# Squares of |a|² of the later frames on VectorE, no state products in block 0, and another order of calls

## The diff under test

Four things change. The two squares of `a_re` and `a_im` of parts 2 and 3 (the second and third frame) are made by VectorE as products of a tile with itself, where ScalarE made them as activations. The products of q with the state are left out for block 0 of frame 0, where the state is zero. Three waits are added (`rotate`, `state`, `shift_state` wait for TensorE's reads, and `add_group` for the rotation). All three lists of calls are in another order. Which engine copies which tile out of PSUM stays as it was.

```diff
-            def squares(n):                                   # ScalarE
-                act.wait_ge(a_dma[n], 32)
-                A(part(lr, n), part(th, n), ACT.Square)
-                A(part(t1, n), part(aa, n), ACT.Square).then_inc(squared_later, 1)
+            def re_im_squares(n):                             # VectorE
+                dve.wait_ge(a_dma[n], 32)
+                TT(part(lr, n), part(th, n), part(th, n), ALU.mult)
+                TT(part(t1, n), part(aa, n), part(aa, n), ALU.mult).then_inc(squared_by_dve, 1)
...
@@ TensorE, apply_group
+                first = f == 0 and j == 0
                 for i in range(G4):
                     for r in ROW_HALVES:
-                        MM(YB[...], lhsT=sc[...], rhs=values(f, g, i), start=True, stop=False)
-                    for r in ROW_HALVES:
+                        x = MM(YB[...], lhsT=sc[...], rhs=values(f, g, i), start=True, stop=first)
+                    for r in ROW_HALVES if not first else ():
                         x = MM(YB[...], lhsT=qT[...], rhs=w[...], start=False, stop=True)
...
@@ ScalarE's list, its first part
             angle(0)
             angle(1)
-            squares(2)
+            logs(2)
             exps(0, 0)
+            sin_cos(0, 0)
+            inverses(2)
             exps(0, 1)
-            sin_cos(0, 0)
+            correction(2)
+            angle(2)
             sin_cos(0, 1)
-            logs(2)
-            inverses(2)
             q_evacuate(0, 2)
-            correction(2)
-            squares(3)
+            logs(3)
...
@@ VectorE's list, its first part, after the change
             re_square(0)
             re_square(1)
             abs_square(0)
             abs_square(1)
+            re_im_squares(2)
+            squared_sum(2)
             tangent(0)
             clip_log(0)
             clip_log(1)
             correct_log(0)
             tangent(1)
             correct_log(1)
+            re_im_squares(3)
             phase(0, 0)
+            squared_sum(3)
             scale(0, 0)
             phase(0, 1)
             rotate(0, 0)
             rotate(0, 1)
             rotate(0, 2)
             rotate(0, 3)
             k_evacuate(0, 0)
             q_evacuate(0, 0)
             clip_log(2)
             tangent(2)
             k_evacuate(0, 1)
...
@@ TensorE's list, its first part
             L_sums(0, 0)
-            L_sums(0, 1)
             Th_sums(0, 0)
             Th_sums(0, 1)
+            L_sums(0, 1)
             transpose_group(0, 0)
+            add_group(0, 0)
+            add_group(0, 1)
             transpose_group(0, 1)
             score_group(0, 0)
             transpose_group(0, 2)
             score_group(0, 1)
             apply_group(0, 0)
-            add_group(0, 0)
-            transpose_group(0, 3)
-            score_group(0, 2)
-            add_group(0, 1)
-            apply_group(0, 1)
...
```

More of the change, by code:

```diff
@@ L519, in _ @@
             q_evacuate(0, 4)
-            exps(1, 0)
+            exps(1, 1)
             q_evacuate(0, 5)
-            y_evacuate(0, 0)
-            exps(1, 1)
-            logs(3)
+            inverses(3)
+            y_evacuate(0, 1)
             q_evacuate(0, 6)
+            correction(3)
             sin_cos(1, 0)
+            y_evacuate(0, 2)
             q_evacuate(0, 7)
-            y_evacuate(0, 1)
-            inverses(3)
+            angle(3)
+            q_evacuate(1, 0)
             k_evacuate(1, 0)
-            q_evacuate(1, 0)
@@ L532, in _ @@
-            correction(3)
-            y_evacuate(0, 2)
+            sin_cos(1, 1)
+            exps(2, 0)
+            k_evacuate(1, 1)
             q_evacuate(1, 1)
-            k_evacuate(1, 1)
-            sin_cos(1, 1)
+            y_evacuate(0, 3)
+            exps(2, 1)
             k_evacuate(1, 2)
-            y_evacuate(0, 3)
             q_evacuate(1, 2)
-            angle(3)
-            exps(2, 0)
-            y_evacuate(1, 0)
             q_evacuate(1, 3)
             k_evacuate(1, 3)
-            exps(2, 1)
@@ L546, in _ @@
             k_evacuate(1, 4)
             q_evacuate(1, 4)
+            y_evacuate(1, 0)
             k_evacuate(1, 5)
             q_evacuate(1, 5)
+            sin_cos(2, 0)
+            k_evacuate(1, 6)
+            xT_evacuate(0)
             y_evacuate(1, 1)
-            sin_cos(2, 0)
+            xT_evacuate(1)
             q_evacuate(1, 6)
-            k_evacuate(1, 6)
+            sin_cos(2, 1)
+            q_evacuate(1, 7)
             k_evacuate(1, 7)
-            q_evacuate(1, 7)
+            xT_evacuate(2)
@@ L750, in k_evacuate, with y_evacuate, xT_evacuate @@
                 dve.tensor_copy(kT[:, g % 2, :], TRK[0:DP, :]).then_inc(k_out, 1)
-            def first_q_evacuate(g):
-                dve.wait_ge(transposed, g + 1)
-                dve.tensor_copy(qT[:, g, :], TRQ[0:DP, :]).then_inc(q_out, 1)
+            def y_evacuate(f, u):
+                dve.wait_ge(applied, QT_FREE + 8 * f + (2 * u + 2))
+                dve.tensor_copy(rows(f, u // 2, u % 2), YB[:, 0:UW]).then_inc(y_out, 1)
+            def xT_evacuate(t):
+                dve.wait_ge(xT_made, t + 1)
+                dve.wait_ge(logits_made, XT_FREE + t + 1 - 2)
+                dve.tensor_copy(xT[:, t % 2, :], XB[:, 0:DM]).then_inc(xT_out, 1)
             def mask_scores(f, g):
@@ L766, in state @@
                 dve.wait_ge(added, ROT_FREE + 8 * f + (2 * u + 2))
+                if f >= 1 and u < 2:
+                    dve.wait_ge(applied, QT_FREE + 8 * (f - 1) + (2 * u + 6))
                 TT(dst[:, c], UB[0:DP, 0:UW], src[:, c], ALU.add).then_inc(state_out, 1)
@@ L778, in _ @@
             re_square(0)
+            re_square(1)
             abs_square(0)
-            re_square(1)
             abs_square(1)
+            re_im_squares(2)
+            squared_sum(2)
             tangent(0)
-            tangent(1)
             clip_log(0)
@@ L786, in _ @@
             correct_log(0)
+            tangent(1)
             correct_log(1)
-            squared_sum(2)
+            re_im_squares(3)
             phase(0, 0)
+            squared_sum(3)
             scale(0, 0)
             phase(0, 1)
-            scale(0, 1)
             rotate(0, 0)
             rotate(0, 1)
+            rotate(0, 2)
+            rotate(0, 3)
             k_evacuate(0, 0)
-            first_q_evacuate(0)
-            rotate(0, 2)
+            q_evacuate(0, 0)
+            clip_log(2)
@@ L798, in _ @@
+            tangent(2)
             k_evacuate(0, 1)
-            first_q_evacuate(1)
+            q_evacuate(0, 1)
             mask_scores(0, 0)
[L801 to L807, removed]
             correct_log(2)
             state(0, 0)
+            mask_scores(0, 1)
+            scale(0, 1)
+            k_evacuate(0, 2)
+            state(0, 1)
@@ L810, in _ @@
+            rotate(0, 4)
+            rotate(0, 5)
+            k_evacuate(0, 3)
             mask_scores(0, 2)
+            rotate(0, 6)
+            state(0, 2)
+            rotate(0, 7)
+            carry_angle(1, 0)
             k_evacuate(0, 4)
[L812 to L815, removed]
             mask_scores(0, 3)
-            carry_angle(1, 0)
+            scale(1, 0)
             k_evacuate(0, 5)
-            scale(1, 0)
+            mask_scores(0, 4)
@@ L820, in _ @@
             phase(1, 0)
-            rotate(0, 7)
+            clip_log(3)
             k_evacuate(0, 6)
+            mask_scores(0, 5)
+            tangent(3)
             carry_angle(1, 1)
-            mask_scores(0, 4)
-            mask_scores(0, 5)
-            state(0, 2)
+            k_evacuate(0, 7)
+            mask_scores(0, 6)
             rotate(1, 0)
-            rotate(1, 1)
-            k_evacuate(0, 7)
             phase(1, 1)
             hop_factors(1)
-            rotate(1, 2)
@@ L833, in _ @@
[L833 to L840, removed]
+            correct_log(3)
+            shift_state(0, 0)
+            state(0, 3)
+            rotate(1, 1)
+            mask_scores(0, 7)
+            shift_state(0, 1)
+            state(1, 0)
+            rotate(1, 2)
             rotate(1, 3)
+            scale(1, 1)
@@ L842, in _ @@
             mask_scores(1, 0)
+            carry_angle(2, 0)
             mask_scores(1, 1)
-            scale(1, 1)
-            state(1, 0)
             rotate(1, 4)
+            state(1, 1)
+            phase(2, 0)
+            scale(2, 0)
+            rotate(1, 5)
+            carry_angle(2, 1)
+            rotate(1, 6)
             mask_scores(1, 2)
[L848 to L851, removed]
             mask_scores(1, 3)
-            rotate(1, 6)
@@ L854, in _ @@
-            phase(2, 0)
+            rotate(1, 7)
+            phase(2, 1)
             state(1, 2)
-            rotate(1, 7)
-            carry_angle(2, 1)
+            hop_factors(2)
+            shift_state(1, 0)
             mask_scores(1, 4)
+            rotate(2, 0)
+            state(1, 3)
+            shift_state(1, 1)
+            rotate(2, 1)
+            rotate(2, 2)
```

(123 more changed lines are left out.)

67 lines of the change are left out of this document (27 added, 40 removed).

## What the kernel has to compute

```python
mag = np.sqrt(a_re * a_re + a_im * a_im)
scale = np.minimum(mag, 0.999) / (mag + 1e-06)
a_re_n, a_im_n = (a_re * scale, a_im * scale)
S_re = np.zeros((B, H, D, D)); S_im = np.zeros((B, H, D, D))
for t in range(S):
    ar, ai = (a_re_n[:, :, t, :, None], a_im_n[:, :, t, :, None])
    new_re = ar * S_re - ai * S_im
    new_im = ar * S_im + ai * S_re
    S_re, S_im = (new_re + np.einsum('bhd,bhe->bhde', k[:, :, t], v[:, :, t]), new_im)
    y[:, :, t] = np.einsum('bhd,bhde->bhe', q[:, :, t], S_re)
# then: x = y by token; route each token to its best expert (capacity 384); relu MLP of the expert;
# then h = x @ w_in; g = max(h, 0) + alpha * min(h, 0); out = g @ w_out
```

## Where the time went without the edit

| | before |
|---|---|
| time, median of 3 runs | 519.65 us (518.85 to 520.82) |
| the profiled execution: time / span | 518.74 / 516.7 us |
| TensorE matmuls, busy in the span | 453.3 us (88%) |
| VectorE, busy | 347.3 us (67%) |
| ScalarE, busy | 269.9 us (52%) |
| attention (last y copied out of PSUM) ends at | 144.4 us |
| experts and MLP | from about 180 us on |

### One profiled run, no edit

One profiled execution on the slowest core, in us unless ns is written; L12 is line 12 of the kernel. 1 busy time (PEld: TensorE's weight loads), 2 busy tenths in 40 slices (PEclk: granted clock), 3 DMA queues, 4 the chain that ended last, 5 costly groups with the idle time before them and its releaser, 6 DMA issues.

```text
span 516.7 us, 9892 instructions
## 1 busy us (share of the span) xinstructions
PE 453.3 (88%) x3712; PEld 409.2 (79%) x3712; DVE 347.3 (67%) x551; ACT 269.9 (52%) x425; POOL 40.1 (8%) x50
## 2 busy tenths in 40 slices
PE   0439989999940699999999989999999999999995
PEld 0227878899830499999999988999989999899985
DVE  2589898863350477777777767787747887478751
ACT  5999998564450466666666653333333333343312
POOL 3000000000037700000000000000030000200002
PEclk9969999999965699999999999999999999999999
DMA  8990000100015886667666672332333333210001
GB/s 310 421 369 2 4 3 3 3 3 3 3 31 200 277 266 196 178 204 217 204 198 198 182 225 67 110 105 91 93 122 115 99 99 108 94 68 1 0 1 63
DMA packets 27149, 63.75 MB, mean 123 GB/s; under 512 B 7894, under 2 KB 9430, under 8 KB 27100
## 3 DMA queue, kind: packets, MB, share of 16 engines
q1 hardware_dynamic: 25564, 58.34, 35.4%
q0 software_dynamic: 1536, 4.74, 2.4%
HBM read 58.28 MB, written 4.76 MB: 122 GB/s over the span
## 4 chain that ended last, share of the span: by engine, by line
PE 82%; DVE 5%; issue 4%; DMA 3%; POOL 3%; ACT 2%; SPq 0%; POOLq 0%; DVEq 0%; ACTq 0%
PE banks L1291 17%; PE banks L1289 17%; PE banks L1290 17%; PE banks L1299 8%; PE banks L1073 4%; PE banks L1300 4%; PE banks L1028 3%; PE banks L1096 2%; PE banks L1059 2%; POOL rows_by_slot L390 2%; PE banks L1099 2%; PE banks L1062 2%; DMA th<-a_im_rows 1%; PE banks L1109 1%; PE banks L1122 1%
## 5 line engine op out<-in xcount | busy, mean ns | idle before, releaser
L944 DVE TENSOR_TENSOR w_lo<-raw_early,w_hi 128x768 fp32r<-128x768 f32 x84 | 80.1, 957 | 30.0 <-ACT w_hi L599 29.0
L644 ACT ACTIVATE g_hi<-g_all 128x512 fp32r<-128x512 f32 x48 | 30.3, 632 | 119.0 <-DVE g_all L1001 119.0
L599 ACT ACTIVATE w_hi<-raw_early 128x768 fp32r<-128x768 f32 x84 | 70.3, 843 | 32.1 <-PE banks L1300 31.9
L1289 PE MATMUL banks<-w_hi,g_hi 128*128 128x384 f32 x192 | 65.1, 339 | 0.5 <-DVE g_lo L1003 0.5
L1291 PE MATMUL banks<-w_hi,g_lo 128*128 128x384 f32 x192 | 65.0, 339 | 0.0
L1290 PE MATMUL banks<-w_lo,g_hi 128*128 128x384 f32 x192 | 64.9, 338 | 0.0
L1299 PE MATMUL banks<-h_hi_lo,w_hi 128*128 128x448 f32 x192 | 64.0, 378 | 0.4 <-DVE h_hi_lo L964 0.4
L1003 DVE TENSOR_TENSOR g_lo<-g_all,g_hi 128x512 fp32r<-128x512 f32 x48 | 33.2, 693 | 44.2 <-ACT g_hi L644 44.2
L1289 PE MATMUL banks<-ys_hi,w_hi 128*128 128x512 f32 x144 | 56.1, 390 | 1.5 <-DVE ys_lo L978 1.5
L1291 PE MATMUL banks<-ys_hi,w_lo 128*128 128x512 f32 x144 | 57.1, 397 | 0.0
L1290 PE MATMUL banks<-ys_lo,w_hi 128*128 128x512 f32 x144 | 56.8, 394 | 0.0
(11 more groups left out here) (146 smaller groups left out, 930.4 us busy)
## 6 DMA issues: line engine op xcount, KB each, us to landing
raw_early<-weights SPq DMA_DIRECT2D x84, 384.0 KB, 3.5
raw_late<-weights SPq DMA_DIRECT2D x28, 384.0 KB, 3.1
xq<-q_rows SPq DMA_DIRECT2D x3, 776.0 KB, 16.5
xq<-rows_by_slot SPq DMA_DIRECT2D x12, 194.0 KB, 4.2
kk<-k_rows SPq DMA_DIRECT2D x3, 768.0 KB, 17.9
vv<-v_rows SPq DMA_DIRECT2D x3, 768.0 KB, 19.3
aa<-a_re_rows SPq DMA_DIRECT2D x2, 768.0 KB, 10.9
th<-a_im_rows SPq DMA_DIRECT2D x2, 768.0 KB, 12.1
```

Of the source, the lines that this page charges most:

```text
L599: A(wh[:, slot, :], raw[slot], ACT.Copy).then_inc(w_hi, 1)
L644: A(gh[:, c % GBUF, :], gg[:, c % GBUF, :], ACT.Copy).then_inc(g_hi, 1)
L944: TT(wl[:, slot, :], raw[slot], wh[:, slot, :].bitcast(F32), ALU.subtract).then_inc(w_lo, 1)
L1289: MM(o, lhsT=whi, rhs=mhi, start=first, stop=False)
```

## Timing with the edit

New time over old: 0.9883, so faster.

| | before | after |
|---|---|---|
| time, median of 5 runs | 519.65 us (518.85 to 520.82) | 513.82 us (512.74 to 514.07) |
| ratio | | 0.9883 (0.9866 to 0.9901) |
| span of the profiled execution | 516.7 us | 510.8 us |
| last y copied out of PSUM starts at | 143.87 us | 138.37 us |
| VectorE busy / ScalarE busy | 347.3 / 269.9 us | 353.6 / 262.1 us |

The account below looks back on a forecast made before the run. The prediction took TensorE's list to set the attention's end, with what follows at 144 us unchanged. Saved work of 2.1 us plus recovered idle time of 1.5 us made 3.6 us, so 516.0 us, range 511.5 to 520.5 us.

Parts of the forecast that it names:

- From 80 us on TensorE is busy all the time and its list sets the end: From 80 us to the attention's end: TensorE busy 20.00 of 20 us, so the attention ends when its list is done.
- TensorE saves 2.1 us of work, all of it state products: In apply_group: the state product is half of 1.07 us, and four groups lose it, 4 x 0.53 = 2.1 us.
- Only 1 to 2 us of TensorE's idle time come back: At 30 to 45 and 60 to 80 us: of 7 us of TensorE idle time, 1 to 2 us come back.
- The logarithms of part 2 ahead of the exponentials are an even trade: On ScalarE before the first rotation: logs(2) ahead of the exps costs what exps(0, 1) behind it gives.
- ScalarE loses 8.5 us where it was full, VectorE gains 7 us where it waited: ScalarE loses four squares of 1.47 us and two table loads of 1.28 us; VectorE gains four products of about 1.75 us.
- The way to the other side: Rival at the start: transfer delays plus clip_log(2), tangent(2) cost 6 us against 3.6 gained, 522 us; slower chance 0.17.
- The feared delay from transfers: On VectorE at the start: squares wait for transfers of parts 2 and 3, two delays of 1.75 us each.
- the work term: TensorE's saving in work: state products left out of four groups, 2.1 us of the 3.6 us sum.

## Review

### Why the prediction was right, and where its sum was short

The main cause: TensorE's list sets the end of the attention, and up to there TensorE has 4.0 us less busy time (113.20 to 109.23 us) and 1.5 us less idle time (30.67 to 29.14 us). The last y is copied out at 138.4 us instead of 143.9 us, and the kernel takes 513.8 us instead of 519.7 us. Of the 4.0 us, 1.9 us are the state products. About 1.3 us are the order of TensorE's calls: scores take 0.89 us behind transposes and 1.09 us behind smaller products or logits, and the new list has 9 groups in the dearer place, the old one 13; logits take 0.32 us behind the smaller products and 0.45 us elsewhere, and four more tiles stand in the cheaper place. The 1.3 us are read from the traces and were not tried by themselves. About 0.5 us is work at the lower clock, by estimate: TensorE was busy for 5.3 us between 30.5 and 40.8 us in the kernel before, with a granted clock of 0.50, and for 4.3 us between 31.4 and 38.2 us in the kernel after, and half of each is what the clock adds. It need not reach the end: with 24 unread matmuls ahead of the first transposes the clock was at its upper level for these, and the attention ended no sooner (118.55 us from TensorE's first matmul to the last y, 118.32 to 118.52 us without them), because VectorE, full in that stretch, released the third transposes at the same time.

The new lists can run with so few waits because the second frame's preparation comes earlier. VectorE squares part 2 while it would wait for ScalarE, its sum is done at 17.0 us instead of 25.4 us, ScalarE takes its logarithms at 23.0 us instead of 35.4 us, in the time in which it would wait for the first frame's sums, and TensorE's first sums of the second frame start at 44.0 us instead of 49.9 us.

The squares without the new order, or the new order without the squares, lose more than all of the gain in the forms tried. With the squares moved to VectorE and the rest of the old order the kernel took 3.4 us more than before. With that, the state products left out, the first frame's sums reordered and one scaling moved behind the first rotations it was still 3.5 us slower; ScalarE then idled 1.8 and 3.1 us in the place of the squares, and took the logarithms of the second frame only at 37.3 us. With the new order and the squares back on ScalarE it took 7.2 us more than the kernel after, of which up to 2.9 us are a wait that the place chosen for another sum made. In these three TensorE idles 8.9, 10.0 and 11.3 us between 30 and 60 us, where it idles about 6.5 us both before and after. The parts therefore don't add up to 5.8 us, and no single one can be given its share of it. That the logarithms alone, moved within the new order, carry it was not tried.

Point by point:

- **From 80 us on TensorE is busy all the time and its list sets the end.** Right. In the profile it has no idle time from 80 us to the last y in either kernel (63.87 of 63.87 us and 58.37 of 58.37 us), and taking work out of it paid: with the state products put back into the kernel after, the stretch from TensorE's first matmul to the last y grew by 1.7 us and the time by 1.0 to 2.0 us.
- **TensorE saves 2.1 us of work, all of it state products.** This is the term that was too small. The products are about right (0.60 us for a group instead of 1.07 us, 1.9 us for four), though their worth depends on the order: left out of the kernel before, they brought 0.9 us, since new waits of 1.0 us came up behind them. But TensorE's busy time fell by 4.0 us (4.9 and 4.6 us in two other profiles of the kernel after). That its other calls cost less or more by what stands ahead of them in the list (1.3 us, above), and that less of them runs at the lower clock, was put at nothing.
- **Only 1 to 2 us of TensorE's idle time come back.** Right in size: 1.5 us did in this profile, and 1.4 and 0.8 us in the two others. 1.2 us of it lie between 60 and 80 us (1.6 to 0.4 us). The 0.4 us are the same with the squares back on ScalarE, so this part belongs to TensorE's new list. It did not come back at the first copies, where the prediction looked for it: between 30 and 45 us TensorE idles as long as before. Still, the two add_groups that now run while the first copies are made are worth something: with them put back behind the second scores the time was 1.2 to 1.6 us more, and the stretch from TensorE's first matmul to the last y 1.0 us more.
- **The logarithms of part 2 ahead of the exponentials are an even trade.** Right for the first rotation, which starts at 32.6 us (32.9 us before). But these logarithms are the start of the second frame's chain, and the prediction counted nothing for its coming earlier.
- **ScalarE loses 8.5 us where it was full, VectorE gains 7 us where it waited.** The sizes held (ScalarE's busy time fell by 7.8 us, VectorE's rose by 6.3 us; two table loads of the attention are gone). The Trainium skill, page "ScalarE: Activation LUTs", section "Table sets: the hidden batching unit", says to batch calls by table set; this list does it in part. Each load is 1283 ns here, as the page's section "What ACT_TABLE_LOAD costs" has it, but the drain of about 1380 ns that it adds does not show: a load starts at 21.74 us and the next activation at 23.04 us. But the relief alone gave nothing, as the run with only the squares moved shows.
- **The way to the other side: clip_log(2) and tangent(2) hold up the second copies.** They do: TensorE waits 1.6 us there for `qT`. But the wait is well spent. With the copies first, TensorE waited less there (0.9 us against 2.1 us) and the kernel took 1.35 us more, since the second frame came later. The feared delay from transfers was real too and small: VectorE waited 1.0 us for part 2, and the first rotation was not later than before.

The sum came out 2.2 us short (3.6 us forecast, 5.8 us measured), and 1.9 us of that are the work term's.

The routing behind the attention adds a little in this profile. From the last y to the first of GpSimd's row writes it takes 8.15 us before (143.87 to 152.02 us) and 7.59 us after (138.37 to 145.96 us), 0.56 us less; 5.5 and 0.56 us make 6.1 us, of which the spans keep 5.9 us. The same matmul of the routing, before and after:

```profile
148.45 0.72 PE L1268 MATMUL banks<-one_hot,after 128*128 128x96 f32 x2
```

```profile
142.81 0.44 PE L1283 MATMUL banks<-one_hot,after 128*128 128x96 f32 x2
```

It ran at half clock before (granted clock 0.50 between 148 and 149 us) and at full clock after (1.00 between 142 and 143 us). This is not the change's doing for certain: in the two other profiles of the kernel after the clock fell earlier, and the same stretch took 7.98 and 7.99 us.

### What to carry to other kernels

When every engine works through a fixed list, the worth of a moved piece is in what its old and new neighbours can then start: here moving 5.9 us of work off a full engine, with the rest of the order kept, made the kernel 3.4 us slower, and the same move is part of a gain of 5.8 us where the lists were reordered and the freed place went to the next frame's logarithms. Look for the engine that is full in the stretch in question before taking away another's wait; a wait of TensorE that is released by a full VectorE does not get cheaper with a faster TensorE. After taking work out of a chain, read the waits again: of the 1.9 us of products only 0.9 us counted in the old order, and most of it in the new one. And where an engine is full, count its busy time as well as its waits: here the same calls took 1.3 us less in another order.

### What was not expected of the hardware

The same group of scores takes TensorE 0.89 us behind transposes and 1.09 us behind the smaller products, at a granted clock of 1.00 both times, and a tile's logits 0.45 us behind transposes or scores and 0.32 us behind the smaller products. Why was not tried.

A higher TensorE clock for 24 more matmuls' worth of activity brought nothing. In the kernel with 24 unread matmuls in TensorE's idle time the clock was 0.89 of full between 30 and 45 us instead of 0.77, and from TensorE's first matmul to the last y it took 118.55 us, as without them (118.32 to 118.52 us). The Trainium skill, page "TensorE: Matmul & The Clock Gate", section "Why this matters for your kernels", says to avoid idle gaps so that the clock stays up; the trace agrees in that the lower level came 6.4 us later with the filler (at 37.8 us instead of 31.4 us, after TensorE had waited 2.0 us for a copy), and shows that the time did not follow.

The moment at which the clock rises again after the routing differs between executions of one kernel. The windows from 171 to 177 us of the kernel after, in its first profile and in its third (last y at 138.37 and 138.50 us, spans 510.8 and 512.5 us):

```profile
171.00:177.00 6.00, 5.70 (x45) 4.94 (x43) 5.83 (x12) 4.76 (x11) 0.59 (x1) 0.97 1.03 385
```

```profile
171.00:177.00 6.00, 5.97 (x40) 5.74 (x39) 5.66 (x10) 4.47 (x10) 1.16 (x1) 0.74 1.04 390
```

The granted clock is 0.97 in one and 0.74 in the other while TensorE finishes the transposes of the routed rows and begins the first expert. The first expert's matmuls start at 173.83 and 174.95 us, and the spans lie 1.7 us apart for 0.13 us of difference at the last y. The second profile says the same: its last y is the earliest of the three (137.66 us), and its span is 511.4 us, 0.6 us more than the first's. So one profile's span is no measure for a change of 1 us here: the length of a stage, or medians of several runs, are. Why it rises when it does stays open.
